# Attention in steps of two tiles, with 64x64 matmul tiles and GpSimd normalising the probabilities

## The edit

One step now takes two tiles (four chunks, "QUANTA" = 18 steps). k and v are loaded to 128 partitions, one load each, with no zeroed halves; scores and values are 64 x 64 x 64 matmuls at four positions of the array. Each of three pairs of PSUM banks holds one step's scores, transposed probabilities, and x; the third pair is used for x and then for its transpose. Probabilities are normalised in SBUF by GpSimd before they are transposed, in four pieces; ScalarE copies x out of PSUM, where VectorE normalised it before. The group loop is unrolled. Three expert units instead of five go to the attention's buffers; the 13 others follow in the expert stage.

```diff
-        bank = [ctx.enter_context(nc.psum_tensor(f"bank{i}", [P, 512], F32)) for i in range(8)]
-        arena = sb("arena", [P, 10 * QW])
-        k_bd = [arena[:, 3 * s * QW:(3 * s + 2) * QW].rearrange("p (e c g t) -> p e c g t", e=2, c=4, g=4)
-                for s in range(2)]
-        v_bd = [arena[:, (6 + 2 * s) * QW:(8 + 2 * s) * QW].rearrange("p (e c g t) -> p e c g t", e=2, c=4, g=4)
-                for s in range(2)]
-        q_sb = [arena[:, (3 * s + 2) * QW:(3 * s + 3) * QW].rearrange("p (c g t) -> p c g t", c=4, g=4)
+        pair_s, pair_t, pair_x = (ctx.enter_context(nc.psum_tensor(f"pair_{n}", [P, 1024], F32)) for n in "stx")
+        bank = [t[:, 512 * i:512 * i + 512] for t in (pair_s, pair_t, pair_x) for i in range(2)]
+        bank += [ctx.enter_context(nc.psum_tensor(f"bank{i}", [P, 512], F32))[:, :] for i in (6, 7)]
+        arena = sb("arena", [P, 9 * QW])
+        q_sb = [arena[:, 2 * u * QW:(2 * u + 1) * QW].rearrange("p (c g t) -> p c g t", c=4, g=4) for u in range(2)]
+        k_sb = [arena[:, (2 * u + 1) * QW:(2 * u + 2) * QW].rearrange("p (c g t) -> p c g t", c=4, g=4)
+                for u in range(2)]
+        v_sb = [arena[:, (4 + u) * QW:(5 + u) * QW].rearrange("p (c g t) -> p c g t", c=4, g=4) for u in range(2)]
+        prob = [arena[:, (6 + u) * QW:(7 + u) * QW] for u in range(2)]
+        probT = arena[:, 8 * QW:9 * QW].rearrange("p (b t) -> p b t", b=8)
...
-        EARLY = RING + 10 * QW // UNIT
+        EARLY = RING + 6 * QW // UNIT
...
-        rowmax = [sb(f"rowmax{i}", [P, 8]) for i in range(2)]
-        rowsum = sb("rowsum", [P, 8])
-        rowsume = sb("rowsume", [P, 8])
-        rowinv = [sb(f"rowinv{i}", [P, 8]) for i in range(4)]
+        rowmax = [sb(f"rowmax{i}", [P, 16]) for i in range(2)]
+        rowsum = sb("rowsum", [P, 16])
+        rowsume = sb("rowsume", [P, 16])
+        rowinv = [sb(f"rowinv{i}", [P, 16]) for i in range(2)]
...
         def groups(eng, body):
-            body(0, 0)
-            body(1, 1)
-            with eng.Fori(1, GROUPS // 2) as pair:
-                body(2 * pair, 0)
-                body(2 * pair + 1, 1)
-            body(GROUPS - 1, 0)
-            body(GROUPS, 1)
+            for g in range(GROUPS + 2):
+                body(g, g % 2)
...
             def load_qk(g, u):
-                wait(sp, s_done, 4 * g + 2 * u - 2)
+                wait(sp, s_done, 2 * g + u - 1)
                 sp.dma_start(q_sb[u].rearrange("p c g t -> p (c g t)"), qT[2 * g + u]).then_inc(qk_in[u], 16)
-                for e in range(2):
-                    sp.dma_start(k_bd[u][64 * e:64 * e + 64, e].rearrange("p c g t -> p (c g t)"),
-                                 kT[2 * g + u, 64 * e:64 * e + 64, :]).then_inc(qk_in[u], 16)
+                sp.dma_start(k_sb[u].rearrange("p c g t -> p (c g t)"), kT[2 * g + u]).then_inc(qk_in[u], 16)
             def load_v(g, u):
-                wait(sp, x_done, 4 * g + 2 * u - 2)
-                for e in range(2):
-                    sp.dma_start(v_bd[u][64 * e:64 * e + 64, e].rearrange("p c g t -> p (c g t)"),
-                                 v[2 * g + u, 64 * e:64 * e + 64, :]).then_inc(v_in[u], 16)
+                wait(sp, x_done, 2 * g + u - 1)
+                sp.dma_start(v_sb[u].rearrange("p c g t -> p (c g t)"), v[2 * g + u]).then_inc(v_in[u], 16)
             def prefetch(n):
                 sp.dma_start(ring[:, bass.ds(n * UNIT, UNIT)], experts[n]).then_inc(prefetched, 16)
             load_qk(0, 0)
+            load_qk(0, 1)
             load_v(0, 0)
-            load_qk(0, 1)
-            with sp.Fori(1, GROUPS) as g:
-                load_v(g - 1, 1)
-                load_qk(g, 0)
-                prefetch(2 * g - 2)
-                load_v(g, 0)
-                load_qk(g, 1)
-                prefetch(2 * g - 1)
...
+            prefetch(0)
+            load_qk(1, 0)
+            load_v(0, 1)
+            prefetch(1)
+            load_qk(1, 1)
+            for g in range(1, GROUPS - 1):
+                for u in range(2):
+                    load_qk(g + 1, u)
+                    prefetch(2 * g + u)
+                    load_v(g, u)
+            load_v(GROUPS - 1, 0)
             load_v(GROUPS - 1, 1)
-            last_reads = [(s_done, TILES - 2), (s_done, TILES), (s_done, TILES), (x_done, TILES - 2), (x_done, TILES)]
+            last_reads = [(s_done, QUANTA - 1), (s_done, QUANTA), (x_done, QUANTA)]
             for n in range(RING, EARLY):
                 sp.wait_ge(*last_reads[n - RING])
...
-                if n == EARLY + 4:
-                    sp.wait_ge(mm2_done, 3)
+                if n == EARLY + 8:
+                    sp.wait_ge(h1_done, 4)
                     sp.dma_start(wout_b, wout_rows[:, GT:FB, :]).then_inc(wout_b_in, 16)
             sp.wait_ge(mm2_done, 5)
-            sp.wait_ge(h1_half, 6)
...
-            def scores(t, k, g):
-                u = (k // 2) % 2
-                if k % 2 == 0:
-                    pe.wait_ge(qk_in[u], 48 * (g + 1))
-                    if isinstance(g, int) and g == 0:
-                        pe.wait_ge(k_zeroed, u + 1)
-                wait(pe, shifted, t - 1)
-                for pair in range(4):
-                    for c in range(2):
-                        cc = 2 * (k % 2) + c
-                        mm = pe.matmul(ps_s[k % 2][64 * c:64 * c + 64, 2 * pair:2 * pair + 2, :],
-                                       q_sb[u][:, cc, pair, :], k_bd[u][:, :, cc, pair, :],
-                                       start=True, stop=True, tile_position=(0, 64 * c))
+            def scores(i, u, g):
+                pe.wait_ge(qk_in[u], 32 * (g + 1))
+                wait(pe, shifted, i)
+                for c in range(4):
+                    for pair in range(4):
+                        at = 256 * (c // 2) + CHUNK * pair
+                        for e in range(2):
+                            h = 64 * (c % 2)
+                            mm = pe.matmul(bank[e][h:h + 64, at:at + CHUNK],
+                                           q_sb[u][64 * e:64 * e + 64, c, pair, :],
+                                           k_sb[u][64 * e:64 * e + 64, c, pair, :],
+                                           start=True, stop=True, tile_position=(64 * e, h))
                 mm.then_inc(s_done, 1)
-            def turn_probs(t, k):
-                pe.wait_ge(exped, t + 1)
-                wait(pe, pT_sb, t)
-                for n in range(4):
-                    mm = pe.transpose(ps_pT[:, n, :], prob[k % 2][:, 2 * n:2 * n + 2, :].rearrange("p a b -> p (a b)"),
-                                      ident[:, :])
+            def turn_probs(i, u):
+                pe.wait_ge(normed, 4 * i + 4)
+                wait(pe, pT_sb, i)
+                for n in range(8):
+                    mm = pe.transpose(pair_t[:, P * n:P * n + P], prob[u][:, P * n:P * n + P], ident[:, :])
                 mm.then_inc(pT_done, 1)
-            def values(t, k, g):
-                u = (k // 2) % 2
-                if k % 2 == 0:
-                    pe.wait_ge(v_in[u], 32 * (g + 1))
-                    if isinstance(g, int) and g == 0:
-                        pe.wait_ge(v_zeroed, 2 * u + 2)
-                pe.wait_ge(pT_sb, t + 1)
-                wait(pe, x_in_sb, t)
-                for pair in range(4):
-                    for c in range(2):
-                        cc = 2 * (k % 2) + c
-                        mm = pe.matmul(ps_x[64 * c:64 * c + 64, P * pair:P * pair + P],
-                                       probT[:, pair, 64 * c:64 * c + 64], v_bd[u][:, :, cc, pair, :],
-                                       start=True, stop=True, tile_position=(0, 64 * c))
+            def values(i, u, g):
+                pe.wait_ge(v_in[u], 16 * (g + 1))
+                pe.wait_ge(pT_sb, i + 1)
+                wait(pe, xT_in_sb, i)
+                for c in range(4):
+                    for pair in range(4):
+                        at = 256 * (c // 2) + CHUNK * pair
+                        for e in range(2):
+                            h = 64 * (c % 2)
+                            mm = pe.matmul(bank[4 + e][h:h + 64, at:at + CHUNK],
+                                           probT[64 * e:64 * e + 64, 4 * (c // 2) + pair, h:h + 64],
+                                           v_sb[u][64 * e:64 * e + 64, c, pair, :],
+                                           start=True, stop=True, tile_position=(64 * e, h))
                 mm.then_inc(x_done, 1)
-            def turn_x(t, slot):
-                pe.wait_ge(x_in_sb, t + 1)
-                wait(pe, xT_in_sb, t)
+            def turn_x(i, slot):
+                pe.wait_ge(x_in_sb, i + 1)
+                for n in range(8):
+                    mm = pe.transpose(pair_x[:, P * n:P * n + P], x_sb[slot][:, P * n:P * n + P], ident[:, :])
+                mm.then_inc(xT_done, 1)
+            def part_logits(i):
+                pe.wait_ge(xT_in_sb, i + 1)
+                wait(pe, l_in_sb, i)
```

(242 more changed lines are left out.)

3 lines of the change are left out of this document (1 added, 2 removed).

## The computation

```python
# q, k, v: (8 batches, 8 heads, 576, 64), in 9 chunks of 64
scores = scale * np.matmul(q_c, k_c.transpose(0, 1, 2, 4, 3))
scores = scores - np.max(scores, axis=-1, keepdims=True)
attn = np.exp(scores)
attn = attn / (np.sum(attn, axis=-1, keepdims=True) + 1e-09)
x = np.matmul(attn, v_c)                 # then (4608 tokens, 512)

logits = x @ phi                         # phi: 512 x 32 slots
d = np.exp(logits - logits.max(0, keepdims=True))
d /= d.sum(0, keepdims=True) + 1e-09
slot_input = d.T @ x                     # 8 experts, 4 slots each
for e in range(E):
    h = np.maximum(slot_input[e] @ w1[e], 0.0)    # 512 x 1024
    slot_out[e] = h @ w2[e]                       # 1024 x 512
c = np.exp(logits - logits.max(1, keepdims=True))
c /= c.sum(1, keepdims=True) + 1e-09
x = c @ slot_out

h = np.maximum(np.maximum(x @ w1, x @ w2), x @ w3)    # 512 x 768 each
out = h @ w_out
```

## The kernel as it stood

| | |
|---|---|
| median of three runs | 438.11 us (431.77 to 438.84) |
| span of the profiled execution | 434.9 us |
| busy in it: TensorE matmul, VectorE, ScalarE, GpSimd | 393.8, 241.8, 183.6, 74.7 us |
| first scores matmul | at 14.1 us |
| last logits matmul of the attention stage | at 191.5 us |
| first expert matmul | at 197.0 us |
| TensorE busy from 250 us on | 177.5 of 185 us |
| mean granted TensorE clock | 0.969 |

### Its profile

How to read it: one execution, slowest core, us unless ns; L and a number is a source line. 1 busy time by engine, 2 the same in 40 slices (tenths; PEclk the granted TensorE clock), 3 DMA queues, 4 the chain that set the end, 5 groups by cost and what they waited for, 6 DMA issues and landing times.

```text
span 434.9 us, 9191 instructions
## 1 busy us (share of the span) xinstructions
PE 393.8 (91%) x3310; PEld 220.2 (51%) x3310; DVE 241.8 (56%) x535; ACT 183.6 (42%) x338; POOL 74.7 (17%) x84
## 2 busy tenths in 40 slices
PE   6879788698868699999999979999999999999997
PEld 3656566576646576644443223444444444444444
DVE  5857667576746477853756865453443444434410
ACT  1434344254424344531154645455445445454432
POOL 6000000000000000000000034443334334333320
PEclk9998989899989699999999989999999999999999
DMA  8999999979999979997999201011111111111122
GB/s 217 286 278 242 257 245 261 258 222 279 257 244 241 245 216 270 314 393 274 401 421 399 81 2 48 25 50 72 50 49 48 48 72 48 48 72 48 48 74 72
DMA packets 21369, 78.02 MB, mean 179 GB/s; under 512 B 3296, under 2 KB 3552, under 8 KB 17248
## 3 DMA queue, kind: packets, MB, share of 16 engines
q1 hardware_dynamic: 21344, 77.67, 58.9%
HBM read 68.22 MB, written 9.44 MB: 179 GB/s over the span
## 4 chain that ended last, share of the span: by engine, by line
PE 67%; DMA 18%; SPq 5%; DVE 4%; issue 2%; ACT 2%; POOL 1%; DVEq 0%; ACTq 0%
PE bank L640 30%; DMA arena<-kT 18%; PE bank L623 7%; PE bank L421 6%; PE bank L395 5%; PE bank L546 3%; PE bank L574 3%; PE bank L430 3%; SPq L323 2%; DVE w_max L910 2%; PE bank L405 2%; PE bank L446 2%; PE bank L453 1%; SPq L317 1%; PE bank L438 1%
## 5 line engine op out<-in xcount | busy, mean ns | idle before, releaser
L640 PE MATMUL bank<-ring 128*128 128x512 f16 x630 | 145.9, 381 | 3.7 <-POOL ring L1177 3.6
L640 PEld LDWEIGHTS bank<-ring 128*128 128x128 f16 x630 | 61.3, 98 | 80.1 <-issue 6.9
L938 DVE SCALAR_TENSOR_TENSOR ring<-bank,ring 128x512 f32<-128x512 f32 x54 | 37.3, 692 | 83.2 <-ACT ring L1074 83.0
L1177 POOL TENSOR_TENSOR ring<-ring 128x512 f16<-128x512 f32 x54 | 62.4, 1156 | 109.4 <-ACT ring L1080 102.0
L395 PE MATMUL bank<-arena 128*64 128x128 f32 x576 | 41.8, 291 | 29.4 <-DMA arena<-kT 29.4
L1080 ACT CAST ring<-ring 128x512 f16<-128x512 f32 x54 | 33.2, 616 | 55.3 <-DVE ring L946 55.3
L987 ACT COPY work<-bank 128x512 f32<-128x512 f32 x36 | 21.1, 585 | 72.6 <-PE bank L430 72.5
L395 PEld LDWEIGHTS bank<-arena 128*64 128x64 f32 x576 | 32.9, 143 | 36.6 <-DMA arena<-kT 30.5
L725 DVE TENSOR_REDUCE rowmax<-bank 128x8 f32<-128x512 f32 x36 | 24.9, 690 | 45.1 <-PE bank L395 45.1
L623 PE MATMUL bank<-work,logits 128*128 (+1 forms) x162 | 44.2, 382 | 1.4 <-DVE ring L946 0.9
L1074 ACT ACTIVATE ring<-bank 128x512 f32<-128x512 f32 x54 | 32.2, 596 | 28.5 <-PE bank L623 28.5
(11 more groups left out here) (120 smaller groups left out, 374.3 us busy)
## 6 DMA issues: line engine op xcount, KB each, us to landing
ring<-experts SPq DMA_DIRECT2D x27, 1024.0 KB, 13.1
arena<-qT SPq DMA_DIRECT2D x18, 512.0 KB, 6.3
arena<-kT SPq DMA_DIRECT2D x36, 256.0 KB, 8.1
arena<-v SPq DMA_DIRECT2D x36, 256.0 KB, 6.3
out<-ring SPq DMA_DIRECT2D x35, 256.0 KB, 2.0
arena<-experts SPq DMA_DIRECT2D x5, 1024.0 KB, 9.3
arena<-w SPq DMA_DIRECT2D x12, 384.0 KB, 14.0
work<-wout SPq DMA_DIRECT2D x1, 1024.0 KB, 7.1
```

The costliest lines, as they stand in the source:

```text
L640: mm = pe.matmul(bank[6 + m % 2][:, :], left, right, start=(r == 0), stop=(r == 3 * FB - 1))
L938: dve.scalar_tensor_tensor(m2[f % 2], bank[3 - 3 * (f % 2) + 1][:, :], H_DOWN, m1[f % 2], ALU.mult, ALU.max).then_inc(m2_done, 1)
L1177: pool.tensor_tensor(h_lo[par][:, f, :], h32[f % 2], h_hi[par][:, f, :], ALU.subtract)\
```

## Forecast, written ahead of the run

TensorE's step of about 8.3 us was taken to bound the attention stage, loads close at about 8: 18 steps 150 us, with start and drain 170 against 190, 20 gained, 2 to 3 returned; forecast 420 us, range 400 to 452.

## Timing with the edit

The kernel now needs 3.0% more time.

The changed kernel takes 448.54 us (446.96 to 449.51) where the kernel before takes 437.51 (431.77 to 438.84, with a fourth run beside the three above): a ratio of 1.030, 95% interval 1.021 to 1.039. It is slower.

A forecast was written before the change was run, and what follows sets the result against it.

The forecast's parts named there:

- the sum: Attention stage: 18 steps of about 8.3 us take 150 us, 170 with start and drain, against 190 before.
- GpSimd's normalising: Attention stage, GpSimd: normalising lies on the loop through two steps, estimated at 12 to 14 us in two, not the limit.
- the 16.6: Attention stage, TensorE: the time in us for two steps, at about 8.3 us each.
- the term put at nothing: Attention stage, GpSimd's loop: no idle time was named for changing between normalising and reduction.
- the wait for k: Attention stage: scores matmuls idle 29.4 us for k; whole-width k and v were to bring loads to about 8 us.
- TensorE's step for two tiles: Attention stage: scores and values about 1.9 us each, transposes 2.1, logits and dispatch 1.2, x copy 1.2; about 8.3 us.
- the weight loads of the four 64 x 64 tiles: Scores and values: without overlap, 3.4 us each, step 11.3 us, end near 470 us; strongest slower case; slower overall 0.19.
- Two more of the expert units: Expert stage: two more units load after the attention stage, returning 2 to 3 us of the gain.

## Looking back

### Why the prediction was wrong

The range of 400 to 452 us held the 448.5 us, but the direction was wrong: 420 us and faster were forecast.

**The main cause, which the sum left out.** On GpSimd the change puts elementwise normalising between reductions across partitions, once per group of two steps, and the engine stands idle for several microseconds at every such change: 5.8 to 7.7 us before a reduction, 7.3 to 12.1 us after one, while its work itself takes 2.33 us a step and 0.45 us a group. Part of the idle time is hidden: three of the eight reductions still start 0.15 us after their input. But each return to normalising starts 5.0 to 9.8 us after the reciprocals it needs, and TensorE waits 32.3 us in all for it. With the reduction replaced by an elementwise multiplication (each partition then keeps its own maximum) the kernel took 413.8 us instead of 448.5 and the attention stage ended 33 us earlier; with the reduction kept and the normalising moved to VectorE it took 415.3 us and the stage ended as early. In the kernel before, which has no such change within the stage, a multiplication of 0.19 us added behind each reduction started 7.5 to 10.7 us late though it waits for nothing. The Trainium skill says, in GPSIMD Engine Reference, section Instruction dispatch, that GpSimd's kernels are loadable, and that the first call to a freshly loaded one costs about 6 us more, with no instruction visible. The traces agree on the size of the shortest pause (5.79 us), and go beyond it: the pause came at every change, in both directions, and on the way to elementwise work it was never under 7.3 us. What makes it 7.3 us in one place and 12.1 in another is not shown.

**The step that failed.** "GpSimd's normalising lies on the loop through two steps, an estimated 12 to 14 us in two, under the 16.6": this put GpSimd's loop below the 16.6 us that TensorE needs for two steps, and named no idle time for GpSimd's change to the reduction and back, which lies on that loop once per two steps. Measured, two steps took 20.7 us, and 16.1 without the changes of kind, set then by TensorE's own order of work; so the rest of the loop did fit under the 16.6, and the term put at nothing is what failed. The trace of the kernel before had the price: its GpSimd goes from reductions to elementwise work once, ahead of the last network, and the view of that line reads

```profile
L1177 POOL TENSOR_TENSOR ring<-ring x54: 1145/1156/1162, 253.7 to 416.8; 128x512 f16<-128x512 f32 x54
L1177 POOLq MODIFY_POOL_CONFIG  x2: 84/84/84, 246.2 to 246.2; - x2
its engine sat idle before it (us, times) until:
  ACT ring L1080: 102.0, 51
  issue: 7.4, 1
```

**What was right.** That whole-width loads would end the wait for k: they ran at 365 GB/s over 10 to 30 us, and the scores idle 3.9 us instead of 29.4. In the two kernels without GpSimd's pauses, where a step of 8 us asks more of the loads, the trace has no wait of TensorE for them from 10 to 160 us either. That TensorE's step for two tiles would come to about 8.3 us: without the pauses it is 8.0. This agreement is in part luck, since scores and values took 1.56 us each where 1.9 was put in, and halts that the sum did not have (told below) filled the difference. And that the weight loads of the four 64 x 64 tiles overlap; had they not, the kernel was to end near 470 us with 3.4 us of weight loads for the scores and again for the values. The 64 loads take 1.43 us: each lasts 134 ns and they start 22 ns apart, where 16 loads of 128 rows, 136 ns each, started 53 ns apart. The Trainium skill, in TensorEngine Tiling (Array Packing), section Key Properties, says that tiles can load weights and multiply in parallel, and the trace agrees with it.

**What was too small.** Two more of the expert units were to load after the attention stage, for 2 to 3 us. The expert stage grew by 7.4 us, from 51.7 to 59.1, and by 6.5 and 6.9 us in the two kernels without the pauses. It had no slack for its last loads: TensorE waited 4.5 us for the last expert's weights, and the matmuls that followed ran at the lower clock, 1.94 us instead of 1.07. Loading one more unit of 1 MB during the attention stage gave 4.1 us back; the other 3.3 were not tried. The attention stage, then, lost 4.1 us instead of gaining, where 29 were to be had (197.0 us before, 167.7 with normalising on VectorE), and the expert stage added 7.4.

**The knock-on of the clock.** TensorE's idle of up to 9.7 us behind GpSimd also cost clock: over 100 to 150 us the granted mean was 0.83 in the changed kernel and 1.00 with the reduction taken away (0.93 with the normalising on VectorE), and at the lower level (1.2 instead of 2.4 GHz) a scores block took 2.60 us instead of 1.56.

**What stays open.** Without GpSimd's pauses TensorE still halts within the block of values matmuls in four of the 18 steps, for 0.7 to 2.5 us, some 6 us in all, with no releaser in the trace. The same place with the reduction replaced, and with the normalising on VectorE:

```profile
77.10 0.70 PE L412 MATMUL pair_x<-arena 64*64 64x64 f32 x21 [1.46 <-issue]
```

```profile
77.33 0.70 PE L411 MATMUL pair_x<-arena 64*64 64x64 f32 x21 [1.67 <-issue]
```

These are not waits for v: the program's waits all stand ahead of the block's first matmul, and TensorE halts in the middle of it, in both kernels at the same four places (12, 21, 30 and 9 records before the block's end). The kernel before, whose loop is not unrolled, has no such halt. That TensorE waits there for instructions of the unrolled loop would fit, but it was not tried. The halts are small beside the 33 us.

### What to carry to other kernels

Before giving an engine a second kind of work, look in the trace for the place where it already changes from one kind to the other, and read the idle time there: on GpSimd it was 7.4 us once, and the change to this kernel made such a pause happen twice in nearly every group, on the loop that sets the step. Price an engine on a loop by the time from its input's arrival to its output, not by its busy time. And when a transfer is pushed behind a stage, check whether the next stage has slack for it: here 1 MB loaded earlier was worth 4.1 us.

### What the runs showed of the hardware that was not expected

64 pairs of weight load and matmul (records, two pairs per fp32 matmul) on four 64 x 64 tiles took 1.56 us, 24 ns per pair, against 68 ns per pair for 16 pairs on 128 x 64 tiles (1.09 us) with twice the columns streamed. For two tiles of tokens that is 1.56 against 2.18 us.
